# MoE rows written in sorted order with their token numbers, and a last stage that begins inside the MoE's last tiles

**Profiler page.** One profiled execution on the slowest core, in us unless ns is written; L12 is line 12 of the kernel. 1 busy time (PEld: TensorE's weight loads), 2 busy tenths in 40 slices (PEclk: granted clock), 3 DMA queues, 4 the chain that ended last, 5 costly groups with the idle time before them and its releaser, 6 DMA issues.

```text
span 1178.2 us, 18453 instructions
## 1 busy us (share of the span) xinstructions
PE 1111.5 (94%) x5844; PEld 937.2 (80%) x5845; DVE 425.7 (36%) x1077; ACT 381.0 (32%) x779; POOL 273.5 (23%) x327
## 2 busy tenths in 40 slices
PE   9999999925999999999977999999999999999998
PEld 9989898824888888888856888888888888888886
DVE  4555555675222225222244322322323222222222
ACT  3666666613222233222334322222222222222221
POOL 8898787202562222112110000000000000000000
PEclk9999999965999999999997999999999999999999
DMA  9999999217111115111142002001000100100000
GB/s 202 219 257 248 212 220 209 66 47 276 40 45 45 45 45 182 40 45 45 36 160 82 1 1 72 0 0 55 16 0 36 36 0 7 64 0 0 36 1 36
DMA packets 71213, 91.98 MB, mean 78 GB/s; under 512 B 33024, under 2 KB 45312, under 8 KB 71168
## 3 DMA queue, kind: packets, MB, share of 16 engines
q1 hardware_dynamic: 67008, 77.79, 24.7%
q0 software_dynamic: 4160, 13.63, 3.5%
HBM read 72.01 MB, written 19.40 MB: 78 GB/s over the span
## 4 chain that ended last, share of the span: by engine, by line
PE 91%; DVE 3%; ACT 2%; issue 2%; DMA 1%; DVEq 0%; ACTq 0%; POOLq 0%; POOL 0%; SPq 0%
PE psum L797 8%; PE psum L798 8%; PE psum L799 8%; PE psum L814 8%; PE psum L815 7%; PE psum L816 7%; PE psum L645 6%; PE psum L729 4%; PE psum L731 4%; PE psum L730 4%; PE psum L754 4%; PE psum L756 4%; PE psum L755 4%; PE psum L620 3%; PE psum L608 2%; PE psum L741 2%
## 5 line engine op out<-in xcount | busy, mean ns | idle before, releaser
L1351 DVE TENSOR_TENSOR g<-psum,g 128x512 f32<-128x512 f32 x96 | 66.3, 691 | 311.8 <-ACT g L976 311.8
L976 ACT ACTIVATE g<-psum 128x512 f32<-128x512 f32 x96 | 57.3, 597 | 320.1 <-PE psum L799 320.0
L797 PE MATMUL psum<-x2T,win_hi 128*128 (+1 forms) x384 | 152.8, 398 | 1.4 <-DVE x2T L1343 1.4
L798 PE MATMUL psum<-x2T,win_hi 128*128 (+1 forms) x384 | 152.4, 397 | 0.0
L814 PE MATMUL psum<-w_hi,gT_hi 128*128 128x512 f32 x384 | 152.4, 397 | 0.0
L799 PE MATMUL psum<-x2T,win_lo 128*128 (+1 forms) x384 | 152.3, 397 | 0.0
L815 PE MATMUL psum<-w_lo,gT_hi 128*128 128x512 f32 x384 | 150.4, 392 | 0.0
L816 PE MATMUL psum<-w_hi,gT_lo 128*128 128x512 f32 x384 | 149.8, 390 | 0.0
L852 ACT ACTIVATE probs<-s_msk,negmax 128x260 f32<-128x260 f32 (+1 forms) x192 | 94.6, 494 | 68.2 <-DVE negmax L1087 50.8
L645 PE MATMUL psum<-v_sb,pT 128*128 128x73 f32 x704 | 107.8, 272 | 7.6 <-ACT pT L877 4.9
L645 PEld LDWEIGHTS psum<-v_sb,pT 128*128 128x128 f32 x704 | 93.4, 191 | 18.5 <-ACT pT L877 9.0
(11 more groups left out here) (184 smaller groups left out, 1859.4 us busy)
## 6 DMA issues: line engine op xcount, KB each, us to landing
qk_raw<-qkT SPq DMA_DIRECT2D x64, 384.0 KB, 6.8
stage<-w SPq DMA_DIRECT2D x12, 1024.0 KB, 6.5
vT_sb<-vT SPq DMA_DIRECT2D x16, 384.0 KB, 5.7
v_sb<-vP SPq DMA_DIRECT2D x16, 384.0 KB
x_rows<-x_sb SPq DMA_DIRECT2D x16, 384.0 KB, 3.4
x<-y_rows SPq DMA_DIRECT2D x24, 256.0 KB, 3.3
out<-o_out SPq DMA_DIRECT2D x24, 256.0 KB, 2.1
win_raw<-w_in SPq DMA_DIRECT2D x16, 256.0 KB, 8.0
```

What stands on the lines that cost most here:

```text
L797: pe.matmul(bank, wh, hi, start=(c == 0), stop=False)
L798: pe.matmul(bank, wh, lo, start=False, stop=False)
```

**Starting point.**

| what | value |
|---|---|
| time, median of 3 runs | 1180.4 us (1180.31 to 1180.44) |
| the profiled execution's own time | 1180.94 us |
| span of the profile | 1178.2 us |
| TensorE (PE) busy | 1111.5 us, 94% of the span |
| VectorE (DVE) busy | 425.7 us, 36% |
| ScalarE (ACT) busy | 381.0 us, 32% |
| GpSimd (POOL) busy | 273.5 us, 23% |
| chain that ended last | PE 91%, DVE 3%, ACT 2%, issue 2%, DMA 1% |

**Reference program.**

```python
def _moe_ref(x, modality_id, w_gate, modality_bias, w1, w2):      # x (3072, 512), w1 (8, 512, 1024), w2 (8, 1024, 512)
    logits = x @ w_gate + modality_bias[modality_id]
    e_idx = np.argmax(logits, axis=1)
    ...
    for e in range(E):
        mask = e_idx == e
        h = np.maximum(x[mask] @ w1[e], 0.0)
        out[mask] = gate_w[mask, None] * (h @ w2[e])
    return out

def _moe2_ref(x, w_in, w_out):                                    # w_in (512, 2048), w_out (2048, 512)
    h = x @ w_in
    g = h * (1.0 / (1.0 + np.exp(-1.702 * h)))
    return g @ w_out
```

**Patch.** The routing tables now also give each slot the place of its token in sorted order without padding, and the scatter writes to that place. A row of `y_rows` and of `x2` has one more column, which holds the token's number; GpSimd copies it into `ys` before each scatter. The last stage reads sorted rows, so each group can be loaded as soon as enough tiles are scattered, whatever the padding was. Its first loads, turns and two up-projection blocks are put among the last two MoE tiles, and PSUM banks are dealt out anew for that. The output tiles are written by GpSimd with indirect DMAs that take the rows' numbers from the added column.

```diff
     x_dram = nc.dram_tensor("x_rows", [N, DM], F32, kind="Internal").ap()
-    y_dram = nc.dram_tensor("y_rows", [N + P, DM], F32, kind="Internal").ap()
+    y_dram = nc.dram_tensor("y_rows", [N + P, YW], F32, kind="Internal").ap()
...
         hT_lo = place("hT_lo", [P, FC, P], F32R)
-        ys = place("ys", [P, DM])
         assert top[0] <= ZS
...
         gT_lo = place("gT_lo", [P, 4, BANK], F32R)
-        x2 = place("x2", [P, GT, DM])
+        x2 = place("x2", [P, GT, YW])
+        ys = place("ys", [P, YW])
         assert top[0] <= ZS - X2W
...
         x2_turned = sem("x2_turned")
+        rows_taken = sem("rows_taken")
+        o_free = sem("o_free")
         x2T_high, x2T_split = sem("x2T_high"), sem("x2T_split")
...
-        XB, HB, HTB, YB = 0, (1, 2), (3, 4), 7
-        OB, FB, X2B = (0, 1, 2, 3), (4, 5), (6, 7)
+        XB, HB, HTB, YB = 0, (1, 2), (3, 4), 5
+        OB, FB, X2B = (2, 3, 4, 5), (0, 1), (6, 7)
...
+            def load_x2(g, t):
+                if g:
+                    sp.wait_ge(x2_turned, g * GT + (t + 1 - GT))
+                    sp.wait_ge(rows_taken, g * GT + (t + 1 - GT))
+                    sp.sem_inc(waited_sp, 1)
+                sp.dma_start(x2[:, t, :], y_dram[0:N].rearrange("(g t p) n -> g t p n", p=P, t=GT)[g, t])\
+                  .then_inc(x2_loaded[t], 16)
+            def rows_of(g):
+                tiles = (g + 1) * GT + E
+                if tiles <= NTILE:
+                    sp.wait_ge(scattered, tiles * 16)
+                else:
+                    sp.wait_ge(scattered, total * 16)
+                sp.sem_inc(waited_sp, 1)
+            rows_of(0)
+            for t in range(GT):
+                load_x2(0, t)
             for q in range(QUARTERS):
...
-            def load_x2(g, t):
-                if not isinstance(g, int):
-                    sp.wait_ge(x2_turned, g * GT + (t + 1 - GT))
-                    sp.sem_inc(waited_sp, 1)
-                sp.dma_start(x2[:, t, :], y_dram[0:N].rearrange("(g t p) n -> g t p n", p=P, t=GT)[g, t])\
-                  .then_inc(x2_loaded[t], 16)
-            def store_rows(g):
+            for g in range(1, GROUPS):
+                rows_of(g)
                 for t in range(GT):
-                    if t % 2:
-                        sp.wait_ge(o_moved_dve, g * 2 + t // 2 + 1 + PRIMED)
-                    else:
-                        sp.wait_ge(o_moved_act, g * 2 + t // 2 + 1 + PRIMED)
-                    sp.sem_inc(waited_sp, 1)
-                    sp.dma_start(out.rearrange("(g t p) n -> g t p n", p=P, t=GT)[g, t], o_out[:, t, :])\
-                      .then_inc(out_stored[t], 16)
-            sp.wait_ge(scattered, total * 16)
-            sp.sem_inc(waited_sp, 1)
+                    load_x2(g, t)
             for t in range(GT):
-                load_x2(0, t)
-            with sp.Fori(0, GROUPS - 1) as g:
-                for t in range(GT):
-                    load_x2(g + 1, t)
-                store_rows(g)
-            store_rows(GROUPS - 1)
-            for t in range(GT):
-                sp.wait_ge(out_stored[t], GROUPS * 16 + DMA)
+                sp.wait_ge(out_stored[t], GROUPS * 16)
...
                       allow_small_or_imprecise_dtypes=True).then_inc(consts_made, 1)
-            pool.iota(iota_dump[:], [[1, 1]], base=N + 1, channel_multiplier=1,
+            pool.iota(iota_dump[:], [[1, 1]], base=N, channel_multiplier=1,
+                      allow_small_or_imprecise_dtypes=True).then_inc(consts_made, 1)
+            pool.iota(iota_slot[:], [[P, SLOTS]], base=0, channel_multiplier=1,
                       allow_small_or_imprecise_dtypes=True).then_inc(consts_made, 1)
...
             def scatter(t):
+                pool.tensor_copy(ys[:, DM:YW], token_f[:, bass.ds(t, 1)]).then_inc(scatter_set, 1)
                 pool.tensor_copy(scatter_col[:, 0:1], scatter_i[:, bass.ds(t, 1)]).then_inc(scatter_set, 1)
-                pool.wait_ge(scatter_set, t + 1)
+                pool.wait_ge(scatter_set, t * 2 + 2)
                 pool.wait_ge(y_moved, t + 1 + PRIMED)
...
+            def take_rows(g):
+                for t in range(GT):
+                    pool.wait_ge(x2_loaded[t], g * 16 + 16)
+                    pool.tensor_copy(out_rows[:, g % 2, t:t + 1], x2[:, t, DM:YW]).then_inc(rows_taken, 1)
+            def store_rows(g):
+                for t in range(GT):
+                    if t % 2:
+                        pool.wait_ge(o_moved_dve, g * 2 + t // 2 + 1 + PRIMED)
+                    else:
+                        pool.wait_ge(o_moved_act, g * 2 + t // 2 + 1 + PRIMED)
+                    pool.wait_ge(rows_taken, g * GT + t + 1)
+                    pool.indirect_dma_start(out, bass.IndirectOffsetOnAxis(out_rows[:, g % 2, t:t + 1], 0),
+                                            o_out[:, t, :], None).then_inc(out_stored[t], 16)
+                for t in range(GT):
+                    pool.wait_ge(out_stored[t], g * 16 + 16)
+                    pool.sem_inc(o_free, 1)
+            take_rows(0)
+            for g in range(GROUPS):
+                if g + 1 < GROUPS:
+                    take_rows(g + 1)
+                store_rows(g)
...
                 down(t, run_of(t))
-            turn_h(last)
-            up(last + 1, run_of(last + 1))
-            down(last, run_of(last))
-            turn_h(last + 1)
-            down(last + 1, run_of(last + 1))
-            pe.wait_ge(win_split, QUARTERS)
-            pe.wait_ge(y_moved, last + 2 + PRIMED)
...
-            for t in range(GT):
-                turn_x2(0, t)
+            turn_h(last)
+            turn_x2(0, 0)
+            turn_x2(0, 1)
+            up(last + 1, run_of(last + 1))
+            turn_x2(0, 2)
+            turn_x2(0, 3)
+            down(last, run_of(last))
+            turn_h(last + 1)
+            pe.wait_ge(win_split, QUARTERS)
             ffn_up(0, 0)
             ffn_up(0, 1)
+            down(last + 1, run_of(last + 1))
+            pe.wait_ge(y_moved, last + 2 + PRIMED)
+            pe.sem_inc(waited_pe, 1)
             with pe.Fori(0, GROUPS - 1) as g:
...
+            act.activation(token_f[:, SLOTS:SLOTS + 1], ident[:, 0:1], ACT.Sigmoid)
             w_highs(0, 0, w1_high)
...
                 w1_highs(t + 2)
-            hT_highs(last)
-            w2_highs(last)
-            relu(last + 1)
-            hT_highs(last + 1)
-            w2_highs(last + 1)
-            act.wait_ge(y_ready, last + 2)
...
                     act.wait_ge(gT_used, g * F2C + (F2C + GT_FREE))
-                    act.wait_ge(out_stored[t], g * 16 + DMA)
+                    act.wait_ge(o_free, g * GT + (t + 1))
                     act.copy(o_out[:, t, :], psum[:, OB[t], :]).then_inc(o_moved_act, 1)
+            hT_highs(last)
+            w2_highs(last)
+            x2_high(0, 0)
+            x2_high(0, 1)
+            relu(last + 1)
+            x2_high(0, 2)
+            x2_high(0, 3)
+            hT_highs(last + 1)
+            w2_highs(last + 1)
             wout_highs(0)
-            for t in range(GT):
-                x2_high(0, t)
+            wout_highs(1)
+            act.wait_ge(y_ready, last + 2)
             gate_chunk(0, 0)
             gate_chunk(0, 1)
-            for q in range(1, QUARTERS):
-                wout_highs(q)
+            wout_highs(2)
+            wout_highs(3)
             with act.Fori(0, GROUPS - 1) as g:
...
             then(dve.tensor_scalar(t0, inv[:, 0:SLOTS], -1.0, None, ALU.add))
-            then(dve.tensor_scalar(t1, t0, 0.0, None, ALU.max))
-            dve.tensor_copy(gather_i[:, 0:SLOTS], t1).then_inc(tables_ready, 1)
+            then(dve.tensor_scalar(token_f[:, 0:SLOTS], t0, 0.0, None, ALU.max))
+            dve.tensor_copy(gather_i[:, 0:SLOTS], token_f[:, 0:SLOTS]).then_inc(tables_ready, 1)
             dve.wait_ge(tables_ready, 1)
-            then(dve.tensor_scalar(t2, t0, 0.0, iota_dump[:, 0:1], ALU.is_lt, ALU.mult))
-            then(dve.tensor_tensor(t1, t0, t2, ALU.add))
+            spare = e_cnt[:, 4:5, :]
+            then(dve.tensor_scalar(e_cnt[:, 4, :], tiles, float(P), None, ALU.mult))
+            then(dve.tensor_tensor(e_cnt[:, 4, :], e_cnt[:, 4, :], count, ALU.subtract))
+            then(dve.tensor_tensor(ends, slot_col, e_cnt[:, 3:4, :].broadcast_to(tab), ALU.is_ge))
+            then(dve.tensor_tensor(ends, ends, spare.broadcast_to(tab), ALU.mult))
+            then(dve.tensor_reduce(t1, ends, AX.X, ALU.add))
+            then(dve.tensor_tensor(t1, iota_slot[:], t1, ALU.subtract))
+            then(dve.tensor_scalar(t2, t0, 0.0, None, ALU.is_ge))
+            then(dve.tensor_scalar(t1, t1, iota_dump[:, 0:1], None, ALU.subtract))
+            then(dve.tensor_tensor(t1, t1, t2, ALU.mult))
+            then(dve.tensor_scalar(t1, t1, iota_dump[:, 0:1], None, ALU.add))
...
                 dve.wait_ge(rows_written, t + PRIMED)
-                dve.tensor_scalar(ys[:], psum[:, YB, :], gates[:, bass.ds(t, 1)], None, ALU.mult)\
```

(34 more changed lines are left out.)

**Estimate beforehand.** TensorE was taken to bound the kernel, busy for 1111.5 of 1178.2 us. From 1180.4 us, minus 17.7 at the seam plus 3.5 at the tail gave 1166.2 us, range 1162.5 to 1170.5.

**Outcome.** The kernel now needs 1.0% less time.

The changed kernel takes 1168.55 us (median of 4 runs, 1167.04 to 1170.14) against 1180.42 us before (median of 4). The ratio is 0.9896 with a 95% interval of 0.9878 to 0.9913: 1.0% faster. Single runs of one kernel here differ by 2 to 3 us, in later sets by up to 10 us. Part of that stands in the first 50 us: three of the ten profiles of the changed kernel and its variants show a granted TensorE clock of 0.93 or 0.94 there and have their first expert matmul at 286.6 to 286.9 us, the seven with 1.00 at 282.7 to 284.0.

What follows compares the result with a forecast made beforehand.

Steps and rivals of the forecast that it cites:

- The seam: Between the MoE's last tile transposes and the last stage's third up-projection block, TensorE waits and low-clock matmuls shrink: gain about 17.7 us.
- The single wait that was foreseen: At the last tile's end, VectorE finishes two w_out halves, gates and multiplies the first block: 2.5 to 3 us stay.
- The tail: After the last matmul, GpSimd issues four indirect stores at 0.98 us each, starting later than SyncE: +3.5 us.
- The added table operations: VectorE's added operations on the routing tables, some 2 us, end before the first gathered rows arrive and should cost nothing.
- The way to the other side: In the MoE, slow 2052-byte-row scatters make each of some 28 tiles wait 1 us: about 1194 us; chance of slower 0.03.
- The second half of `w_out` in time: In the last stage, the second half of w_out is split later, but before the fifth block needs it; no cost given.
- the other groups' stores hidden: In the last stage, stores of all groups but the last hide behind TensorE; no cost given.

**Why the prediction was right, and where two of its terms were not.**

The forecast was 1166.2 us, within 1162.5 to 1170.5, and the time is 1168.55 us against 1180.42 before. The main cause is that TensorE no longer idles between the mixture of experts and the last stage: from the transposes of the last expert tile to the third up-projection block it takes 14.8 us instead of 34.3. With the start inside the last tiles undone and all else kept, the kernel took 1183.12 us, its longer tail included, no faster than the kernel before: of the 17.4 us won from those transposes to the last matmul (570.7 to 553.4 us) that start carries 13.9.

- **The seam was to give 17.7 us.** It gave 19.5 between the two marks, less 1.6 us for the turns that now stand ahead of the first mark, less 2.1 us behind the second: 15.8 us. The single wait that was foreseen, VectorE splitting two of the four parts of `w_out` before the gates and the first product, was put at 2.5 to 3 us and measured 2.28. What was not counted is the clock behind it: at 617 to 619 us the granted clock was 0.50, and matmuls started 0.43 us apart instead of 0.23. That is about 1.5 of the 2.1 us, since two traces of the same seam without a lower clock take 537.0 us from the third block to the last matmul, against 538.5 here; the remaining 0.6 us stay open. With the order on VectorE and ScalarE changed so that TensorE waits neither there nor for the next rows, the kernel took 1165.65 us beside 1169.25 for the changed kernel.
- **The tail was to cost 3.5 us.** It cost 8.9 (14.1 us from the last matmul to the end instead of 5.2), and this is the term that was mis-sized. Four indirect issues by GpSimd instead of four direct ones by SyncE was the right mechanism for its first part: the last issue is done 5.7 us after the last matmul instead of 2.5, 3.2 us more. The forecast's own figures (four times 0.98 us against 1.81, and a start some tenths later) add up to some 2.5 us and not 3.5; what they lacked are the pauses, since one issue follows the other after 1.28 us. With only the order of the last blocks changed, so that three of the issues hide, 3.7 us came back. The other 5.7 us the forecast put at nothing, without a word on them: GpSimd is now the last engine to finish, and the kernel ends 6.2 us after GpSimd's last instruction, even when that is a 0.18 us copy and SyncE does the stores. With the last group stored by SyncE (in sorted places, so the result is not the right one) the tail was 5.2 us again and the kernel took 1160.58 us. With GpSimd's stores alone put into the kernel before, the tail grew from 5.2 to 14.0 us.
- **The added table operations were to cost nothing.** They gave most of 2.9 us that nobody had forecast, which is luck. VectorE's first big split starts 2.8 us later, so it no longer runs beside GpSimd's issue of the first gather, which takes 1.15 us instead of 3.15. With these operations alone added to the kernel before, their result unused, the issue took 1.14 us, the first expert matmul came at 283.4 instead of 285.6 us and the kernel took 1178.99 us against 1182.09 (the interval of their ratio reaches 1, so the two marks in the trace are the better evidence). The GPSIMD Engine Reference of the Trainium skill (section Specifications) says that GpSimd's SBUF interfaces are shared with VectorE and contend with its instructions that have two SBUF inputs. The split, a subtraction of two tensors in SBUF, is such an instruction, and the traces agree: 3.15 us of issue beside it, 1.15 us without it.
- **The way to the other side, rows of 2052 bytes slowing every tile,** did not come: the median scatter landed 3.3 us after its issue instead of 2.8, and from the first expert matmul to the last tile's transposes it took 318.2 us instead of 316.6, which the four turns of x2 explain: with the turns behind that stretch again and the wider rows kept, it took 316.5 us. (The trace has 26 scatters, where the forecast reckoned with some 28.)
- **The second half of `w_out` in time, and the other groups' stores hidden:** both held; between the third block and the last matmul the trace shows no wait of TensorE.

So the sum came out 2.4 us low because the errors of +5.4 (tail), +1.9 (seam) and -2.9 us (first gather) partly cancel; they leave 4.4 us between the two profiled spans, whose difference was 9.8 us where the medians differ by 11.9. Without the 2.9 us that nobody had forecast the time would have been some 1171.4 us, outside the range. A range that holds is no proof that each term does.

**What to carry to other kernels.**

Before work is moved to another engine at the very end of a kernel, ask which engine then finishes last and price its ending: here GpSimd as the last engine to finish cost some 6 us, more than the 3.2 us by which its stores were issued later. When a wait is taken away from the busiest engine, look at what was hidden beneath it: here, with the seam reordered so that the wait of 2.28 us was gone, a load that stood behind four 128x1 copies on GpSimd came up at once as a wait of 3.7 us (1169.67 us, nothing won), and only moving those copies as well made the gain real (1165.65 us). And judge a change by marks along the trace, since what it changes in one place can be of either sign.

**What the runs showed of the hardware.**

- An idle time of 2.28 us of TensorE at the seam was followed by a spell at the lower clock in four of six traces with that same seam (granted 0.50 for some 3 us), and by none in the two others. From the third block to the last matmul's end it then takes 538.4 to 538.6 us in those four, and 537.0 in the two others. What decides it no run shows.
- GpSimd's small work stretches beside VectorE's splits: in the changed kernel a 128x1 copy takes 0.18 us at 600 us, where VectorE is idle, and 1.61 and 2.26 us at 606 and 608 us, beside a split (605.43 to 609.9 us). Four such copies took 0.55 us without a split beside them, and 2.65 or 4.03 us with one.
- GpSimd's profile rows end with the issue: the stores' rows take 0.97 us each, and the data land 2.7 us after the issue (median of 24). The page Perfetto Trace Analysis of the Trainium skill (section DMA Instruction — SWDGE (GPSIMD)) says that the profile's end of such an instruction is the end of descriptor generation and not of the data's movement. The trace agrees as far as it shows this: the last row ends at 1160.0 us and DMA traffic goes on until after 1161.
